# Row copies ahead of tanh, and the first FFN's first block of h started inside the last attention pair

**Profiler page.** One profiled execution on the slowest core, in us unless ns is written; L12 is line 12 of the kernel. 1 busy time (PEld: TensorE's weight loads), 2 busy tenths in 40 slices (PEclk: granted clock), 3 DMA queues, 4 the chain that ended last, 5 costly groups with the idle time before them and its releaser, 6 DMA issues.

```text
span 846.1 us, 14981 instructions
## 1 busy us (share of the span) xinstructions
PE 807.9 (95%) x4744; PEld 629.1 (74%) x4745; DVE 436.9 (52%) x1026; ACT 303.0 (36%) x750; POOL 251.3 (30%) x307
## 2 busy tenths in 40 slices
PE   5999999998999998999989998999999999999996
PEld 3555555555888877888778887788889888888885
DVE  5878887785433432334233423333355746566653
ACT  4676776672111311113010211112114446555642
POOL 4676667677810000000010000100021233333333
PEclk9999999999999999999999989999899999999999
DMA  8244443422300001000010000000035076655654
GB/s 185 57 110 110 104 96 96 101 55 63 104 9 1 0 1 38 14 0 0 12 37 0 1 1 25 26 1 0 14 95 179 30 237 227 217 186 181 213 199 138
DMA packets 82722, 66.90 MB, mean 79 GB/s; under 512 B 62682, under 2 KB 62682, under 8 KB 82672
## 3 DMA queue, kind: packets, MB, share of 16 engines
q1 hardware_dynamic: 77728, 60.56, 24.3%
q0 software_dynamic: 3760, 5.38, 1.9%
q10 hardware_dynamic: 1184, 0.30, 0.2%
HBM read 60.59 MB, written 8.83 MB: 82 GB/s over the span
## 4 chain that ended last, share of the span: by engine, by line
PE 79%; DMA 9%; issue 4%; DVE 3%; POOL 2%; ACT 2%; POOLq 1%; ACTq 0%; DVEq 0%
PE psum L1308 46%; PE psum L1238 6%; PE psum L1216 6%; PE psum L1187 6%; DMA xg<-out_dram,rec_next 5%; DMA out_dram<-y_rows,rec_now 3%; PE psum L1427 3%; PE psum L1172 2%; PE psum L1452 2%; PE psum L1345 2%; PE psum L1432 2%; PE psum L1353 1%; PE psum L1457 1%; ACT x_rows L631 1%; POOL rec_next L576 1%
## 5 line engine op out<-in xcount | busy, mean ns | idle before, releaser
L1012 DVE TENSOR_TENSOR g<-psum,g 128x512 f32<-128x512 f32 (+1 forms) x80 | 51.0, 638 | 270.1 <-ACT g L735 269.8
L735 ACT ACTIVATE g<-psum 128x512 f32<-128x512 f32 (+1 forms) x80 | 44.4, 555 | 357.6 <-PE psum L1308 357.6
L531 POOL DMA_INDIRECT lists<-rec,slot_i x18 | 18.4, 1024 | 384.6 <-DVE slot_i L945 380.6
L1308 PE MATMUL psum<-g_hi,wo_hi 128*128 128x512 f32 (+1 forms) x320 | 118.9, 371 | 0.4 <-DVE g_lo L1016 0.3
L1308 PE MATMUL psum<-g_lo,wo_hi 128*128 128x512 f32 (+1 forms) x320 | 118.4, 370 | 0.0
L1308 PE MATMUL psum<-g_hi,wo_lo 128*128 128x512 f32 (+1 forms) x320 | 118.1, 369 | 0.0
L506 POOL TENSOR_SCALAR probs<-probs,row_inv 128x384 f32<-128x384 f32 (+2 forms) x96 | 97.7, 1027 | 58.7 <-DVE row_inv L838 58.7
L1308 PE MATMUL psum<-x_hi,wi_hi 128*128 128x512 f32 x256 | 104.5, 408 | 2.8 <-DVE x_lo L881 2.7
L1308 PE MATMUL psum<-x_lo,wi_hi 128*128 128x512 f32 (+1 forms) x256 | 102.3, 400 | 0.0
L1308 PE MATMUL psum<-x_hi,wi_lo 128*128 128x512 f32 x256 | 102.2, 399 | 0.0
L648 ACT ACTIVATE probs<-psum,neg_max 128x576 f32<-128x576 f32 (+2 forms) x144 | 74.5, 526 | 21.8 <-DVE neg_max L831 18.7
(11 more groups left out here) (208 smaller groups left out, 1301.1 us busy)
## 6 DMA issues: line engine op xcount, KB each, us to landing
w_half<-in_moe_w_dram SPq DMA_DIRECT2D x64, 512.0 KB, 4.2
q_rows<-in_q_dram SPq DMA_DIRECT2D x32, 144.0 KB, 3.0
out_dram<-x_rows SPq DMA_DIRECT2D x18, 256.0 KB, 2.0
k_rows<-in_k_dram SPq DMA_DIRECT2D x30, 144.0 KB, 3.1
v_rows<-in_v_dram SPq DMA_DIRECT2D x32, 128.0 KB, 2.3
w_raw<-in_moe_w_in_dram SPq DMA_DIRECT2D x16, 256.0 KB, 3.4
w_raw<-in_moe_w_out_dram SPq DMA_DIRECT2D x16, 256.0 KB, 2.6
v_rows<-in_v_dram SPq DMA_DIRECT2D x32, 16.0 KB, 2.3
```

What stands on the lines that cost most here:

```text
L1012: dve.tensor_tensor(g_f, h_ps[:, f % 2, 0:w], g_f, ALU.subtract).then_inc(g_done, 1)
L1308: mm = pe.matmul(dst, w, m, start=(first and n == 0), stop=(last and n == 2), skip_group_check=True)
```

**Timings so far.**

- time, median of 3 runs: 842.06 us (841.32 to 844.7)
- the profiled execution: its time, its span: 847.72 us, 846.1 us
- busy: TensorE, VectorE, ScalarE, GpSimd: 807.9, 436.9, 303.0, 251.3 us
- mean granted TensorE clock: 0.984
- TensorE's waits at line 1353 for copied rows: 14.2 us
- first FFN in the trace: about 198 to 650 us

**Computes.**

```python
# attention: softmax(q k^T / 8) over blocks of 64, block row >= block column, times v
x = attn_out.transpose(0, 2, 1, 3).reshape(2304, 512)
# first FFN
h = x @ w_in                 # 512 -> 2048
g = h - np.tanh(h)
x = g @ w_out                # 2048 -> 512
# routed FFN
do_compute = x @ w_skip > 0
e_idx = argmax(xc @ w_gate)                  # one of 8 experts for each token that computes
gate_w = softmax(xc @ w_gate)[e_idx]
out[do_compute] = xc + gate_w * (relu(xc @ w1[e]) @ w2[e])     # 512 -> 1024 -> 512
```

**Modification.** Three things are changed. ScalarE's copy of a row tile (`rows`) is issued ahead of the tanh of the same f, no longer behind it, and doesn't wait for what that tanh waits for. In the last chunk, whose tiles are 256 wide, g, g_hi and g_lo are used as four buffers in place of two, and tanh's wait for `g_used` is loosened to match. The split of the first chunk of x is done during the last pair on ScalarE and VectorE, and TensorE issues half of the first block of h ahead of the last pair's first weighted sums and the other half behind its last ones. The first two blocks of h of the first chunk go to two banks of PSUM that the scores of the steps 2 and 3 used, and the first output product waits until both are read.

The functions `three`, `hidden`, `output`, `x_of` and `split_x` are moved up in the text; the diff shows their changed lines.

```diff
+        h_first_ps = psum[:, 1024:2048].rearrange("p (b n) -> p b n", b=2)
+        def g_at(buf, f, last):
+            if last:
+                return buf[:, f // 2 % 2, REST * (f % 2):REST * (f % 2) + REST]
+            return buf[:, f % 2, :]
+        def h_at(f, first, last):
+            return (h_first_ps if first and f < 2 else h_ps)[:, f % 2, 0:tokens(0, last)]
...
 ScalarE
+            def split_x(c, last=False, parts=range(KC)):
+                for kk in parts:
+                    high((rest_hi if last else x_hi)[:, kk, :], x_of(x_t, c, kk, tokens(c, last))).then_inc(xc_hi, 1)
                 if more:
                     keys_out(u + 1, 1)
+                else:
+                    act.wait_ge(dve_full, D_TURN["q", u, 1])
+                    split_x(0, parts=range(0, 2))
                 exp(u, 2)
...
             first_out(u, 2)
+            split_x(0, parts=range(2, KC))
             first_out(u, 3)
             many_x(u)
             few_x(u)
-            split_x(0)
...
                 for f in range(FT):
-                    act.wait_ge(h_done, FT * c + f + 1)
-                    if not (first and f < 2):
-                        act.wait_ge(g_used, FT * c + f - 1)
-                    act.activation(g[:, f % 2, 0:n], h_ps[:, f % 2, 0:n], ACT.Tanh).then_inc(tanh_done, 1)
                     if 4 <= f < 4 + NR and not first:
                         rows(c - 1, f - 4)
+                    act.wait_ge(h_done, FT * c + f + 1)
+                    if last and f >= 4:
+                        act.wait_ge(g_used, FT * c + f - 3)
+                    elif last:
+                        act.wait_ge(g_used, FT * c)
+                    elif not (first and f < 2):
+                        act.wait_ge(g_used, FT * c + f - 1)
+                    act.activation(g_at(g, f, last), h_at(f, first, last), ACT.Tanh).then_inc(tanh_done, 1)
...
 VectorE
             invert(PAIRS - 1, 3)
+            dve.wait_ge(few_out, PPB)
+            dve.wait_ge(many_out, PPB)
+            split_x(0, parts=range(0, 2))
             second_out(PAIRS - 1, 2)
+            split_x(0, parts=range(2, KC))
             second_out(PAIRS - 1, 3)
...
             dve.wait_ge(few_out, PAIRS)
             dve.wait_ge(many_out, PAIRS)
-            split_x(0)
...
 TensorE
+            def hidden(c, f, first, last, parts=range(KC)):
...
+                if parts[-1] == KC - 1:
+                    mm.then_inc(h_done, 1)
...
                 if f == 0 and not first:
                     pe.wait_ge(x2_out, KC * c)
+                if f == 0 and first:
+                    pe.wait_ge(g_done, 2)
...
             turn_first(u, 2)
             turn_second(u, 2)
+            pe.wait_ge(exped, exps(u, NST - 1))
+            pe.wait_ge(raw_used, PAIRS)
+            hidden(0, 0, True, False, range(0, 2))
             weigh_many(u, (0, 1))
             turn_first(u, 3)
             turn_second(u, 3)
             weigh_many(u, (2, 3, 4))
             weigh_few(u)
+            hidden(0, 0, True, False, range(2, KC))
...
                 for f in range(FT):
-                    hidden(c, f, first, last)
+                    if not (first and f == 0):
+                        hidden(c, f, first, last)
...
-            pe.wait_ge(raw_used, PAIRS)
```

More of the change, by code:

```diff
@@ L657, in few_x, with x_of @@
                 high(x_t[:, x_at(u):x_at(u) + BLK * FEW], o_few).then_inc(few_out, 1)
+            def x_of(src, c, kk, n):
+                return src[:, bass.ds(c * CH + kk * TOK, n)]
+            def split_x(c, last=False, parts=range(KC)):
+                for kk in parts:
+                    high((rest_hi if last else x_hi)[:, kk, :], x_of(x_t, c, kk, tokens(c, last))).then_inc(xc_hi, 1)
             act.dma_start(k_rows[:, 0, :, 0:BLK], heads(k, 0)[0].rearrange("(t p) d -> p t d", p=QT)).then_inc(qk_in[0], 16)
@@ L689, in _ @@
             few_x(u)
[L692 to L697, removed]
             def rows(c, t):
@@ L843, in invert, with x_of, split_x @@
                     dve.tensor_scalar(p, p, row_inv[:, j, 0:1], None, ALU.mult).then_inc(long_normed, 1)
+            def x_of(src, c, kk, n):
+                return src[:, bass.ds(c * CH + kk * TOK, n)]
+            def split_x(c, last=False, parts=range(KC)):
+                n = tokens(c, last)
+                for kk in parts:
+                    dve.wait_ge(xc_hi, KC * c + kk + 1)
+                    low = rest_lo[:, kk, :] if last else x_of(x_lo, c, kk, n)
+                    dve.tensor_tensor(low, x_of(x_t, c, kk, n), (rest_hi if last else x_hi)[:, kk, :], ALU.subtract).then_inc(xc_lo, 1)
             queries_out(0, 0)
@@ L1009, in chunk @@
                     n = FT * c + f + 1
-                    g_f = g[:, f % 2, 0:w]
+                    g_f = g_at(g, f, last)
                     dve.wait_ge(tanh_done, n)
-                    dve.tensor_tensor(g_f, h_ps[:, f % 2, 0:w], g_f, ALU.subtract).then_inc(g_done, 1)
+                    dve.tensor_tensor(g_f, h_at(f, first, last), g_f, ALU.subtract).then_inc(g_done, 1)
                     dve.wait_ge(g_done, n)
-                    dve.tensor_copy(g_hi[:, f % 2, 0:w], g_f).then_inc(g_hi_done, 1)
+                    dve.tensor_copy(g_at(g_hi, f, last), g_f).then_inc(g_hi_done, 1)
                     dve.wait_ge(g_hi_done, n)
-                    dve.tensor_tensor(g_lo[:, f % 2, 0:w], g_f, g_hi[:, f % 2, 0:w], ALU.subtract).then_inc(g_lo_done, 1)
+                    dve.tensor_tensor(g_at(g_lo, f, last), g_f, g_at(g_hi, f, last), ALU.subtract).then_inc(g_lo_done, 1)
                     if f == 3 and not first:
@@ L1263, in weigh_few, with three, output @@
                 mm.then_inc(few_done, 1)
+            def three(dst, pairs_of, first, last):
+                for n, (w, m) in enumerate(pairs_of):
+                    mm = pe.matmul(dst, w, m, start=(first and n == 0), stop=(last and n == 2), skip_group_check=True)
+                return mm
+            def hidden(c, f, first, last, parts=range(KC)):
+                if not (first and f < 2):
+                    pe.wait_ge(g_done, FT * c + f - 1)
+                for kk in parts:
+                    if f == 0:
+                        pe.wait_ge(xc_hi, KC * c + kk + 1)
+                        pe.wait_ge(xc_lo, KC * c + kk + 1)
+                    wh, wl = wi_hi[:, kk, P * f:P * f + P], wi_lo[:, kk, P * f:P * f + P]
+                    xh = (rest_hi if last else x_hi)[:, kk, :]
+                    xl = rest_lo[:, kk, :] if last else x_lo[:, bass.ds(c * CH + kk * TOK, CH)]
+                    mm = three(h_at(f, first, last), ((wh, xh), (wh, xl), (wl, xh)), kk == 0, kk == KC - 1)
+                if parts[-1] == KC - 1:
+                    mm.then_inc(h_done, 1)
+            def output(c, f, first, last):
+                w = tokens(c, last)
+                pe.wait_ge(g_hi_done, FT * c + f + 1)
+                pe.wait_ge(g_lo_done, FT * c + f + 1)
+                if first:
+                    pe.wait_ge(raw_used, PAIRS + f + 1)
+                if f == 0 and not first:
+                    pe.wait_ge(x2_out, KC * c)
+                if f == 0 and first:
+                    pe.wait_ge(g_done, 2)
+                for d in range(KC):
+                    wh, wl = wo_hi[:, f, P * d:P * d + P], wo_lo[:, f, P * d:P * d + P]
+                    gh, gl = g_at(g_hi, f, last), g_at(g_lo, f, last)
+                    mm = three(acc_ps[:, d, 0:w], ((wh, gh), (wh, gl), (wl, gh)), f == 0, f == FT - 1)
+                mm.then_inc(g_used, 1)
             turn_keys(0, 0)
```

**Outcome.** Faster: a run takes 2.8% less time than it did.

The changed kernel takes 819.74 us (median of 4 runs, 817.64 to 821.84), the kernel before beside it 843.38 us (4 runs). The ratio is 0.9715, with a 95% interval of 0.9667 to 0.9763: 24 us less, 20 to 28 us by the interval. In a second comparison the same kernel gave 820.71 us and 0.9720 (0.9696 to 0.9744), 23.6 us.

A forecast was written before the change was run, and what follows sets the result against it. TensorE was taken to bound the kernel where the change acts, busy in nine tenths of nearly every slice. 842.1 - 14.5 (row stops and g) - 4.8 (start) = 822.8 us; predicted 823, 8 times in 10 between 819.5 and 828.

The forecast's parts named there:

- The direction: Whole kernel: faster by over 0.5% with chance 0.96, within 0.5% 0.03, slower 0.01.
- the two places: Where TensorE waits: at transposes of rows in the first FFN (14.2 us), and at the start of the first FFN.
- the mechanism: ScalarE's row copy, put ahead of the tanh, runs during the next hidden block, so TensorE's 14.2 us of waits go.
- the stops: Transposes of rows: TensorE waits 12 times, 1.2 us each, for ScalarE's copy of the preceding row tile; 14.2 us should go.
- The wait for g in the last chunk: 1.0 us wait, VectorE's ordering chain, moves ahead slightly more than TensorE's lead; with the row stops 14.5 us for both.
- The start of the first FFN: Sums end near 197.9 us, six more matmuls near 199.3, against first h complete at 204.17: 4.8 us gained.
- the two early subtractions of VectorE: Before VectorE's copy at 191.29: 2.5 us at 1.27 us each, against 1.35 us idle; copy and sums about 1.7 us later.
- The cost that the prediction feared: First FFN: ScalarE waits for transposes, g comes late, TensorE pays over 14.2 us, sums delayed: 848 us; no separate chance given.
- the routed stage shifts whole: The routed stage starts from the first FFN's end, so it should shift whole; no gain or loss of its own.

**Why the prediction missed its range.**

The prediction said 822.8 us, the kernel before's 842.1 us less 14.5 us in the stretch of the first FFN and 4.8 us at its start, with 819.5 us as the low end of the range. The change saves 24 us (ratio 0.9715, interval 0.9667 to 0.9763; 23.6 us in a second comparison). Put on the same 842.1 us that is 818.1 us (the kernel before took 843.4 us beside the change's 819.7). This is 1.4 us under the range, and the intervals of both comparisons reach into it. What is clear of noise is that the gain is larger than the 19.3 us forecast: the two intervals start at 20.0 and 21.6 us. The direction, the two places and the mechanism were right; the sizes of two terms were too small, that of the stops above all.

**The main cause of the gain** is that TensorE no longer stops twelve times for ScalarE's copy of transposed rows. That copy stood behind a tanh, and the tanh waited for the output product right ahead of the transposes. With only the copies put ahead of the tanh the kernel took 827.7 us, 15.5 us less than before. With ScalarE's order left alone and TensorE's transposes moved ahead of the output product it took 825.8 us, 17.6 us less. Two cures of one queue order give the same within their intervals (14.0 to 17.0 us and 15.5 to 19.7 us).

**The step that failed: the stops were costed by their waits.** The prediction took the 14.2 us that the profile books as waits, 1.2 us a stop. The first two chunks compared got shorter by 4.38 us each (99.24 to 94.86 us), with three stops in each: 1.46 us a stop, where the wait reads 1.24 us. The wait is counted from the modelled end of the last product to the start of the transposes, but in an unbroken stream the next instruction starts 0.23 us behind the start of the last, 0.16 us ahead of its modelled end at 0.39 us. The first product behind a stopped transpose lost another 0.06 us. Nine such stops and three shorter ones of 1.23 us in the last chunk are 16.8 us, 2.6 us more than the prediction put down, and the row copies without a new wait behind them measured 17.0 us (15.5 to 18.6). The mean granted clock was the same in the chunks compared, 0.98.

**The wait for g in the last chunk** was expected to go as well, for 0.3 us of gain, with g in four buffers. The changed kernel with two buffers measured the same ratio (0.9719 against 0.9720, 2 us either way), so the times don't resolve what the buffers bring; at an equal clock the traces show 1.1 us in the last stretch of the first FFN. What the prediction didn't see is that the shorter last chunk runs into another chain: GpSimd scatters the lists, loads three of them and gathers rows, and TensorE waits 1.3 to 1.5 us for the third gather (3.05 us in the kernel with the row copies alone). With the row copies ahead of tanh and a semaphore for each gather this wait went; the time was 826.1 us against 827.7 us, a difference within the intervals of the two.

**The start of the first FFN** was put at 4.8 us and gave 6.0 us in the trace, from the last pair's scores to the first tanh. Of these, 0.6 us are a fall of the clock in the profiled execution of before, which the 4.8 us held as well, since they were counted from the same trace. The prediction charged the two early subtractions of VectorE with the 1.27 us that they took in the old place; they took 0.65 us in the new one. In the old place GpSimd was splitting weights beside them, with subtractions of two SBUF tensors; in the new one it multiplies by a column, and its four operations took 4.67 us in place of 3.43 us instead. That GpSimd's different work is the reason is argued from these rows; no run changes it alone. VectorE's copy came no later, and the last sums ended at 197.1 us where 197.9 was reckoned, in an execution that ran 0.6 us later from the scores on: 0.3 us of delay, not 1.7 us. (Of the 1.7 us the charge for the subtractions explains 1.2 us, 2.5 us less the 1.35 us that VectorE stood idle; for the other 0.5 us the prediction gives no row.) The Trainium skill, in GPSIMD Engine Reference, Specifications, says that GpSimd's SBUF interfaces are shared with VectorE and contended by VectorE instructions with two SBUF inputs. The trace agrees that both slow down, and shows that the loss can fall on either of them: 1.27 against 0.65 us for VectorE, 4.67 against 3.43 us for GpSimd. GpSimd's extra 1.24 us are nearly the 1.30 us that the two subtractions took. As a time, the start alone measured 5.0 us (3.3 to 6.7), which contains both numbers.

The early split was most of it. With x split early and the whole first block of h behind the sums the kernel took 820.4 us, a ratio of 0.9735 against 0.9720, and its first tanh came 1.0 us later behind the scores; with the whole block ahead of the sums it took 819.6 us, 0.9715.

**What wasn't in the sum at all is the clock.** In the profiled execution of before it stood at 0.91 over 190 to 210 us, behind the waits for x_lo; in that of after it was 1.00 there. Two other kernels with the old start had no such fall in their profiled executions, and a third had it, so it comes and goes; with it the first tanh came 0.6 us later. The falls behind the logits blocks come in both kernels, 1.6 or 3.4 us each in the profiled execution of before, 0 or 1.6 us in that of after. In the changed kernel they are most of the scatter, which went from 6 us to 0.6 us when they were taken away. The two profiled executions happened to differ by 6.8 us in them, which is most of the reason why their spans are 30.1 us apart and the medians 24 us.

**Not accounted for:** the row copies alone (15.5 us) and the early start alone (5.0 us) add up to 20.5 us, the whole change measured 23.6 us. Of the rest the traces place 2.3 us in the last chunk, between the fourth logits block and the last logits. The buffers of g, which let GpSimd's chain start 1.5 us earlier there, are the likely reason; no run shows it, and with intervals of 1.5 us or more either way on each part the rest is hardly clear of noise.

**The cost that the prediction feared**, a ScalarE that waits for transposes so that g comes late for the next hidden blocks, didn't come. TensorE's only wait for a part of g after the change is 0.3 us, as long as before.

**That the routed stage shifts whole** held: 192.9 us from the last logits to the end before, 192.2 us after.

**What to carry to other kernels.**

When a copy frees a buffer that the busiest engine needs next, look at what stands ahead of it in its own queue: if that waits for the busiest engine's latest work, the copy always runs while the engine stands, and moving either one place cures it. Cost a stop by the distance between starts with and without it, not by the wait that the profile books; here 1.46 us against 1.24. After the cure, look for the chain that is next (here a gather that had never been waited for), and compare the granted clock stretch by stretch before explaining a difference of two spans.

**What the runs showed of the hardware.**

TensorE's granted clock fell behind a block of 16 small fp32 logits products of 3.5 us, though the profile showed no idle time of the engine: 4.00 of 4.00 us busy at 0.50 to 0.57. The same kernel had falls of 1.6 us behind two blocks in one execution and behind all four in another, and in the second comparison its times ran from 816.4 to 822.3 us. The Trainium skill, in TensorE: Matmul & The Clock Gate, under Why this matters for your kernels, asks that there be no long idle gaps between bursts of matmuls. The 3.05 us wait for the third gather, with a clock of 0.57 behind it, agrees with that; the logits blocks are falls without a gap. In four parts between large products the same work left the clock at 0.998 or 0.999 and saved 6.4 us; doubled, it took the mean clock to 0.970 to 0.981 and 13 us beyond its own time.

It stays open what in such a block brings the fall, and why the fall behind one and the same block is 0, 1.6 or 3.4 us from one execution to the next; no run here controls either.
